# A fused linear attention and mixture-of-experts kernel: three waits and steps put elsewhere in the order

## What was changed

The scatter's landing is waited for at the start of the next tile's step instead of at the end of its own, and for the very last one after the loop. The norm of pass 0 (two small VectorE operations and a square root of ScalarE) goes from the list of pass 1 to the end of the list of pass 0, and pass 0's scaling goes from ScalarE to VectorE. In the list of the whole passes, the output projection step 3 goes from ahead of the first half of the attention output to between its two halves.

```diff
 STEPS = [
...
-    ("lev", "turn_back", 0), ..., ("lev", "turn_back", 1), ("pre", "sines", 1), ("pre", "rotate", 1), ("finA", "out", 3),
-    ("lev", "output", 0), ("lev", "output", 1), ("lev", "products", 0), ("lev", "state", 0), ("sq", "squares", 0), ("sq", "squares", 1),
+    ("lev", "turn_back", 0), ..., ("lev", "turn_back", 1), ("pre", "sines", 1), ("pre", "rotate", 1),
+    ("lev", "output", 0), ("finA", "out", 3), ("lev", "output", 1), ("lev", "products", 0), ("lev", "state", 0), ("sq", "squares", 0), ("sq", "squares", 1),
...
 ZERO_STEPS = [
...
-    ("emb", "names_turned", 0), ("lev", "state", 1),
+    ("emb", "norm", 1), ("emb", "names_turned", 0), ("lev", "state", 1),
 ]
 ONE_STEPS = [
-    ("lev", "turn", 0), ("lev", "turn", 1), ("glu", "norm", 0), ("lev", "warm", WARM_TURNS), ...
+    ("lev", "turn", 0), ("lev", "turn", 1), ("glu", "scale_here", 0), ("lev", "warm", WARM_TURNS), ...
...
-    ("lev", "turn", 6), ("lev", "turn", 7), ("glu", "scale", 0), ("lev", "first", 0), ...
+    ("lev", "turn", 6), ("lev", "turn", 7), ("lev", "first", 0), ...
...
# VectorE (ScalarE's part of "norm" likewise waits for m + x + 1)
                             elif step == "norm":
-                                dve.wait_ge(sm["ssq_ready"], (m + 1) * U)
+                                dve.wait_ge(sm["ssq_ready"], (m + x + 1) * U)
...
-                                dve.wait_ge(sm["rms_ready"], m + 1)
+                                dve.wait_ge(sm["rms_ready"], m + x + 1)
...
+                            elif step == "scale_here":
+                                dve.wait_ge(sm["rinv_ready"], m + 1)
+                                for s_ in range(U):
+                                    w.tensor_scalar(xn[s_], xs[s_], rinv[:, s_:s_ + 1], None, ALU.mult).then_inc(sm["xn_ready"], 1)
# GpSimd, at the end of scatter(i, t, u, col)
-                        pool.wait_ge(rows_out[u], (i + 1) * 32)
-                        pool.sem_inc(sm["slot_free"], 1)
...
+                    def landed(i, u):
+                        pool.wait_ge(rows_out[u], i * 32)
+                        pool.sem_inc(sm["slot_free"], 1)
+
                     def step_(i, t, u, col, next_, more):
+
+                        if u == 1:
+                            landed(i + 1, 0)
+                        elif not more:
+                            landed(i, 1)
+                        else:
+                            with pool.If(i > 0):
+                                landed(i, 1)
...
+                    pool.wait_ge(rows_out[1], used * 32)
```

More of the change, by code:

```diff
@@ L103 @@
     ("lev", "level", 6), ("pre", "own", 0), ("finA", "out", 0), ("finA", "out", 1),
-    ("lev", "turn_back", 0), ("pre", "own", 1), ("pre", "sines", 0), ("pre", "rotate", 0), ("finA", "out", 2), ("lev", "turn_back", 1), ("pre", "sines", 1), ("pre", "rotate", 1), ("finA", "out", 3),
-    ("lev", "output", 0), ("lev", "output", 1), ("lev", "products", 0), ("lev", "state", 0), ("sq", "squares", 0), ("sq", "squares", 1),
+    ("lev", "turn_back", 0), ("pre", "own", 1), ("pre", "sines", 0), ("pre", "rotate", 0), ("finA", "out", 2), ("lev", "turn_back", 1), ("pre", "sines", 1), ("pre", "rotate", 1),
+    ("lev", "output", 0), ("finA", "out", 3), ("lev", "output", 1), ("lev", "products", 0), ("lev", "state", 0), ("sq", "squares", 0), ("sq", "squares", 1),
     ("finA", "out", 4), ("finA", "out", 5), ("sq", "signs", 0), ("sq", "signs", 1),
@@ L132 @@
     ("lev", "output", 2), ("lev", "output", 3), ("lev", "products", 1),
-    ("emb", "names_turned", 0), ("lev", "state", 1),
+    ("emb", "norm", 1), ("emb", "names_turned", 0), ("lev", "state", 1),
 ]
 ONE_STEPS = [
-    ("lev", "turn", 0), ("lev", "turn", 1), ("glu", "norm", 0), ("lev", "warm", WARM_TURNS), ("lev", "turn", 2), ("lev", "turn", 3),
+    ("lev", "turn", 0), ("lev", "turn", 1), ("glu", "scale_here", 0), ("lev", "warm", WARM_TURNS), ("lev", "turn", 2), ("lev", "turn", 3),
     ("lev", "turn", 4), ("lev", "turn", 5), ("lev", "warm", WARM_TURNS),
-    ("lev", "turn", 6), ("lev", "turn", 7), ("glu", "scale", 0), ("lev", "first", 0), ("lev", "warm", WARM_TURNS),
+    ("lev", "turn", 6), ("lev", "turn", 7), ("lev", "first", 0), ("lev", "warm", WARM_TURNS),
     ("lev", "turn", 8), ("lev", "turn", 9), ("lev", "warm", WARM_TURNS),
@@ L862, in body @@
                             elif step == "norm":
-                                act.wait_ge(sm["ms_ready"], m + 1)
+                                act.wait_ge(sm["ms_ready"], m + x + 1)
                                 s.activation(rms[:, :], ms[:, :], ACT.Sqrt).then_inc(sm["rms_ready"], 1)
```

## The computation

```python
# linear attention with a complex decay, B, H, S, D = 4, 8, 768, 48
for t in range(S):
    new_re = ar * S_re - ai * S_im          # ar, ai: the decay of this position, magnitude at most 0.999
    new_im = ar * S_im + ai * S_re
    S_re, S_im = new_re + k[t] (x) v[t], new_im
    y[:, :, t] = einsum('bhd,bhde->bhe', q[:, :, t], S_re)
x = y as (3072 tokens, 384)
# gated layer, 384 -> 1536 -> 384
xn = x / sqrt(mean(x * x) + 1e-6) * rms_g
x = (silu(xn @ w_gate) * (xn @ w_val)) @ w_out
# eight experts, one for each token, 384 -> 1024 -> 384
expert = argmax(normed(x) @ normed(expert_emb).T / tau);  gate_w = its softmax probability
out[token] = gate_w * (relu(x @ w1[expert]) @ w2[expert])
```

## Where the time went without the edit

| | |
|---|---|
| time, median of 3 runs | 1243.18 us (1238.11 to 1245.22) |
| the profiled execution: its time, its span | 1244.92 us, 1242.9 us |
| mean granted TensorE clock | 0.98 of full speed |
| TensorE matmul busy | 1158.4 us (93%) |
| VectorE, ScalarE, GpSimd busy | 812.3, 621.1, 350.7 us |
| TensorE busy, 280 to 930 us | 636.92 of 650 us |
| TensorE busy, 930 to 1243 us | 295.53 of 313 us |
| ScalarE idle for TensorE, just before 103.70 us | 2.82 us |

### Its profile

How to read it: one execution, slowest core, us unless ns; L and a number is a source line. 1 busy time by engine, 2 the same in 40 slices (tenths; PEclk the granted TensorE clock), 3 DMA queues, 4 the chain that set the end, 5 groups by cost and what they waited for, 6 DMA issues and landing times. The chain is left out here.

```text
span 1242.9 us, 46302 instructions
## 1 busy us (share of the span) xinstructions
PE 1158.4 (93%) x19939; PEld 1010.3 (81%) x19939; DVE 812.3 (65%) x1629; ACT 621.1 (50%) x1326; POOL 350.7 (28%) x342
## 2 busy tenths in 40 slices
PE   1777899999999999999999999999998999999996
PEld 0446779878797979888796979788877999999996
DVE  5885968677686768677776867636266455545553
ACT  4757365564746466564746465453434334433442
POOL 7140433330605133330605133300002232232221
PEclk9979899999999999999999999999998999999998
DMA  6222321030302021030302120000305533343411
GB/s 165 66 65 41 104 45 36 14 68 3 79 4 61 20 47 35 15 67 3 79 4 59 23 47 9 10 22 3 117 9 201 184 130 100 109 143 131 137 39 30
DMA packets 157140, 78.34 MB, mean 63 GB/s; under 512 B 131019, under 2 KB 144875, under 8 KB 156960
## 3 DMA queue, kind: packets, MB, share of 16 engines
q1 hardware_dynamic: 148560, 59.04, 18.2%
q0 software_dynamic: 4384, 11.88, 3.3%
q10 hardware_dynamic: 4016, 4.73, 1.1%
HBM read 66.15 MB, written 11.06 MB: 62 GB/s over the span
## 5 line engine op out<-in xcount | busy, mean ns | idle before, releaser
L1157 PE MATMUL pO<-wo_sb,hid 128*128 128x384 f32 x576 | 204.8, 494 | 1.6 <-issue 1.3
L938 ACT ACTIVATE silu<-pGV 128x256 f32<-128x256 f32 x144 | 55.1, 383 | 217.8 <-PE pGV L1143 217.3
L1157 PEld LDWEIGHTS pO<-wo_sb,hid 128*128 128x128 f32 x576 | 102.3, 190 | 56.8 <-issue 1.7
L1141 PE MATMUL pGV<-xT_hi,wg_hi 128*128 128x256 f32 x432 | 133.8, 310 | 0.5 <-DVE hid L721 0.4
L1479 ACT ACTIVATE h_hi<-pH 128x256 fp32r<-128x256 f32 x128 | 49.1, 384 | 164.9 <-PE pH L1424 164.9
L504 POOL TENSOR_TENSOR qcs<-qin,kin 128x384 f32<-128x384 f32 x24 | 24.5, 1019 | 356.4 <-issue 334.1
L721 DVE TENSOR_TENSOR hid<-silu,pGV 128x256 f32<-128x256 f32 x144 | 59.4, 414 | 100.1 <-ACT silu L938 99.5
L1142 PE MATMUL pGV<-xT_lo,wg_hi 128*128 128x256 f32 x432 | 121.0, 280 | 0.4 <-issue 0.4
L1143 PE MATMUL pGV<-xT_hi,wg_lo 128*128 128x256 f32 x432 | 121.0, 280 | 0.0
L1141 PE MATMUL pGV<-xT_hi,wv_hi 128*128 128x256 f32 x432 | 121.0, 280 | 0.0
L1143 PE MATMUL pGV<-xT_hi,wv_lo 128*128 128x256 f32 x432 | 120.9, 280 | 0.0
(11 more groups left out here) (310 smaller groups left out, 3198.1 us busy)
## 6 DMA issues: line engine op xcount, KB each, us to landing
raw<-in_moe_w SPq DMA_DIRECT2D x20, 768.0 KB, 6.2
w_sb<-in_moe_w SPq DMA_DIRECT2D x16, 768.0 KB, 9.7
re<-in_a_re SPq DMA_DIRECT2D x24, 192.0 KB, 2.9
im<-in_a_im SPq DMA_DIRECT2D x24, 192.0 KB, 3.4
qin<-in_q SPq DMA_DIRECT2D x24, 192.0 KB, 2.9
kin<-in_k SPq DMA_DIRECT2D x24, 192.0 KB, 3.5
vin<-in_v SPq DMA_DIRECT2D x24, 192.0 KB, 3.7
routed_rows<-x ACTq DMA_DIRECT2D x24, 192.0 KB, 2.4
```

Of the source, the lines that this page charges most:

```text
L938: s.activation(act_g[f % 2], pGV[f % 2][:, 0:TOKS], ACT.Silu).then_inc(sm["act_ready"], 1)
L1141: mm.matmul(to, hi, x_hi[:, kk, :], start=(kk == 0), stop=False)
L1157: ins = mm.matmul(pO[:, 0:HD], hid[:, f, s_ * P:(s_ + 1) * P], wo_sb[:, f, :], start=(f == 0), stop=(f == NF - 1))
```

## Timing with the edit

The kernel needs nearly the same time, 0.41% less.

| | before | after |
|---|---|---|
| time, median of 13 runs each | 1243.18 us (1238.11 to 1247.75) | 1237.02 us (1234.65 to 1239.57) |
| ratio after / before | | 0.9959, 95% interval 0.9948 to 0.997 |
| span of the profiled execution | 1242.9 us | 1233.1 us |

A forecast was written before the change was run, and what follows sets the result against it. TensorE, busy 1158.4 of 1242.9 us, was taken as the bound, so only gaps, first passes and tail could give. Norm 2, projection step 1.5 and landing 2.5 us sum to 6 us: from 1243.2 to about 1237.5 us, between 1231 and 1244.

The forecast's parts named there:

- The output projection step: Before the first tile's products: four long matmuls split only that tile's burst, where issue gaps total 2.6 us; counted 1.5 us.
- The landing: Kernel's end: last scatter's landing wait overlaps the loop's empty turns, nothing changes inside the expert stage; counted 2.5 us.
- The norm: Start of pass 1: table load moves into ScalarE's idle time, scale to VectorE; frees up to 2.6 us, counted 2.
- The way to the slower side: Ten passes: the split makes new fetch or semaphore gaps of about 1 us each, giving 1248 us; slower by over 0.5%: 0.06.

## Review

### Why the prediction of about 6 us came true, and where its terms were off

The kernel went from 1243.18 to 1237.02 us, ratio 0.9959 or 5.1 us; a second timing gave 0.9935 or 8.1 us. The main cause is twofold. TensorE, which bounds this kernel, waits less, as long matmuls now split a burst of small ones and a ScalarE table load has left the turns of pass 1; and the last scatter's landing now overlaps with empty loop turns. The profiles show a tail 2.2 us shorter, passes 1.7 us shorter on the mean (their gaps 2.6 us less), and a start of pass 1 that is 1.1 us shorter. None of it is a new speed of any engine. That the sum of the forecast came out is in part luck: the norm was counted about twice too high, and the other timings below say that the shares of the three parts in the whole time are not settled.

**The output projection step: forecast 1.5 us, found 1.7 to 2.6 us in the passes.** The prediction said that this step splits the burst of small matmuls (two halves of the attention output, then the products) of the first tile only, and that gaps put down to "issue" ahead of those products would shrink. That held. In the profile before, the gap before the first tile's products stood in two of the passes, 2.6 us in all. In the four kernels with the moved step the profile shows none, or one of 0.2 to 0.4 us. But part of it only moved: in one of these two passes a gap in the second tile's output halves grew from 0.4 to 1.6 us on the mean, as much as the first one had been worth. On the other side the gaps before the second tile's products shrank a little, from 5.1 to 5.6 us in three kernels to 4.5 to 4.8 us in four (between 130 and 930 us, summed from the timelines). The prediction counted neither. TensorE's gaps from pass 2 to the end of the passes were 17.1 us on the mean of three kernels with the old order and 14.5 us on that of four with the new; the stretch itself took 744.3 and 742.6 us, and 744.9 us in one of the four. With this step alone the kernel took 1242.09 us where the kernel before took 1244.35 (0.4 to 4.0 us by the interval of the ratio). Splitting the second tile's burst as well took the gaps before its products from 5.5 to 2.0 us, those of the passes to 10.7 us and the kernel to 1235.46 us.

What such a gap is can be read in the traces: TensorE waits for instructions. All 125 gaps of over 0.3 us put down to issue, in eight profiles, stand at the same place within a block of 256 instructions of TensorE's queue, and each ends 1.1 to 1.6 us after a packet of 16 KB of the instruction queue. The Trainium skill, page "Runtime: NRT & Kernel Launch", section "Instruction fetch mechanics", says that an engine streams its instructions in blocks of 16 KiB, of 256 instructions each, while it executes, and that the cost of crossing a block is mostly hidden. The traces agree with both sizes, and with "mostly": the kernel before has 148 such packets and 19 such gaps, of up to 2.2 us. That explains both effects of the moved step. The places where a gap can arise are fixed in the count of instructions. Long matmuls ahead of such a place give the next block time to arrive; without them in the next block, the wait can come back there. This last step is argued from the orders that were measured; no kernel shifted the count of instructions by itself.

**The landing: forecast 2.5 us, found 2.2 us in the profile.** The prediction said that nothing changes inside the expert stage, and that the last landing now overlaps with the turns of GpSimd's loop that do nothing. Both held: the stage was 282.44 to 282.47 us from its first to its last matmul in all eight profiles, and the tail after it was 12.0 us in each kernel with the old wait and 9.8 us in each kernel with the new one. The last scatter's own landing took 2.1 us. The prediction named the median landing of 6.1 us but could not have saved that much by this profile; the landing of the last scatter itself was the bound. With this wait alone moved the kernel took 1239.98 us against 1244.35, a ratio of 0.9955, or 5.6 us (4.0 to 7.2). That is more than the 2.2 us of the tail, and what the rest is stays open.

**The norm: forecast 2 us, found 1.1 us in TensorE's stretch and about 1 us in the time.** The prediction said that ScalarE sets the pace of the turns at the start of pass 1, that a scale of 1.11 us leaves that path, and that a table load of 1.28 us and a root of 0.20 us go where ScalarE sits idle for 2.82 us. The steps that were off are two. The first is that the load fits into that idle time: in the kernels with the moved norm it first waits 0.3 to 1.4 us for VectorE's mean squares, and the first evacuation of a turned tile then comes 0.98 to 1.41 us after TensorE's first transpose of the pass, where three of the four kernels without it have 0.76 us. The second is the count of 2 us out of the 2.6 us freed: behind ScalarE, TensorE's transposes were the next limit, and ScalarE now waits 0.3 to 0.5 us before each of the next evacuations. ScalarE's stretch from the first evacuated turn to the first turned-in tile, which leaves the delay out, was 8.42 us in every kernel with the moved norm and 9.7 to 10.1 us in those without, 1.5 us less. TensorE's, from its first transpose of pass 1 to its first turn-in, was 8.92 us on the mean of four kernels and 10.06 us on that of the other four, 1.1 us less. Of the time, the medians show 0.8 us, once with the norm alone (1243.51 against 1244.35) and once with it taken out of the whole change (1238.77 against 1237.98), both inside the noise. Waits on VectorE's copies in pass 1 may have taken some of it back.

**The way to the slower side** was a new gap for instructions or a semaphore, of about 1 us in each of ten passes. The moved step found its inputs ready each time. A gap for instructions did grow by about 1.1 us, but in one pass and not in ten, and by 0.3 us in another. In the kernel where the second tile was split too, waits on a semaphore did arise (3.7 us in eight waits on VectorE's state), as the first half of the output had moved ahead of a step that had covered that latency.

The sum of what the profiles show is 5.0 us with the passes by their length (1.7 + 2.2 + 1.1) and 5.9 us with them by their gaps. The first timing gives 5.1 us (3.7 to 6.5) and the second 8.1 us (6.0 to 10.1). The parts timed alone are 2.2, 5.6 and 1.2 us by their ratios, 9.0 us in all. So the gain of the whole is shown, and so are the three places where the profiles have it; how the measured time divides between them is known to 2 or 3 us at best.

### What to carry to other kernels

- When an engine that bounds the kernel shows gaps put down to issue inside a burst of very small instructions, count its instructions: here every such gap of over 0.3 us stood at the same place in a block of 256. Put a few long instructions ahead of the place; look at the next block too, where the gap may come back, and see that the half that now comes earlier doesn't run into the wait that the long ones used to cover.
- A wait for a transfer at the end of a loop body costs all of itself at the exit, even where it costs nothing in the loop. Move it behind whatever the engine still has to do, and size the gain by that last transfer and not by the median of all.
- A change of a few microseconds is read from its own stretch in several profiles: here such a stretch repeats within 0.8 us, some of them within hundredths, where the whole time of one kernel spreads over 3 to 10 us. Take the stretch on the engine that bounds the kernel, and let it begin ahead of everything that was moved: ScalarE's stretch, which began behind the moved load, showed 1.5 us, and TensorE's showed 1.1 us.

### What the runs showed of the hardware

- Bursts of TensorE matmuls of 32 columns of weights and 48 columns of data, each with its weight load, run fast (the 64 matmul records of one half of the output started within 0.71 us, about 11 ns apart), and at one place in a block of 256 instructions they stand still in some of the blocks, for up to 2.2 us. Such a gap ended 1.1 to 1.6 us after a packet of 16 KB of the instruction queue, 125 times of 125; the packets took 0.9 to 1.9 us each. Four matmuls of 384 columns in the middle of a burst removed or shrank some of these gaps and left others.
- Scatters of 128 rows of 1536 bytes by GpSimd landed 2.1 to 7.2 us after issue. The median was 6.1 us in the profile before and 2.6 us in that after, though the kernel issues the same scatters in the same order, so one profile's median of such landings is no figure to build on.
- After its last scatter had landed (2.1 us after issue at 1232.44), the kernel before needed about 8.4 us more to the end of the span for the loop turns that do nothing and the end of the program.
